# Turning the experts' h tiles on VectorE and through memory instead of on TensorE, with first products two tiles ahead

### Which function is being tuned?

```python
def _moe2_ref(x, w_gate, w1, w2):          # x 3072 x 512, w1 8 x 512 x 1024, w2 8 x 1024 x 512
    logits = x @ w_gate
    expert_idx = np.argmax(logits, axis=1)
    ...
    for e in range(E):
        mask = expert_idx == e
        xe = x[mask]
        h = np.maximum(xe @ w1[e], 0.0)
        ye = h @ w2[e]
        out[mask] = gate_w[mask, None] * ye
```

### What does the change do?

VectorE turns h of the tiles from 2 on in 32x32 blocks straight from the accumulators into `h_sb`; GpSimd stores that tile to DRAM and reads it back in four parts, which moves the blocks to their places. ScalarE then takes the relu and the upper part from `h_t`, VectorE the lower part by max and subtract. TensorE's loop has the first products of tile t+2 and then the second products of tile t, and no transposes of h. VectorE writes the result rows of a tile after lo of the next tile's h, and GpSimd sends them one turn of the loop later. The split of an expert's eight chunks is parted in two fours around the tile's other work, and each later weight chunk is loaded only when the one before it has landed.

```diff
+    h_dram = nc.dram_tensor("h_by_quadrant", [TMAX, P, EF], F32, kind="Internal").ap()
...
+        with ExitStack() as ph:
+            sb("below_ht", [P, 2 * KT * P + (WCH - 1) * CW + 3 * EF + DM], F32, ph)
+            h_t = sb("h_t", [P, 4, 2, 4, 32], F32, ph)
...
         def y_bank(t):
-            return 6 if isinstance(t, int) and t == 1 else 5
+            return 6 if isinstance(t, int) and t == 0 else 5
...
@@ -512,7 +518,12 @@
                 with sp.Fori(2, experts) as k:
                     e = load_sched(sp, R_EXP, k, 0, E - 1)
                     for c in range(WCH):
-                        sp.wait_ge(e_lo_done, upto(e_lo_done, k * WCH + (c + 1 - WCH)))
+                        parted = sp.snap(upto(e_lo_done, k * WCH + (c + 1 - WCH)), min_val=1, max_val=E * WCH)
+                        landed = sp.snap(k * 16 + 16 if c else k * 16, min_val=32, max_val=16 * E)
+                        sp.wait_ge(eraw_in[c - 1], landed)
+                        sp.sem_inc(load_go, 1)
+                        sp.wait_ge(e_lo_done, parted)
+                        sp.sem_inc(load_go, 1)
                         sp.dma_start(e_chunk(c), w_exp[bass.ds(e, 1), c].rearrange("o p n -> (o p) n")).then_inc(eraw_in[c], 16)
@@ -581,11 +592,12 @@
                 order, off = load_sched(pe, R_ORD, t, 1, E), load_sched(pe, R_OFF, t, 0, WCH)
                 pe.wait_ge(xg_lo_done, t * 2 + 1)
-                pe.wait_ge(relu_done, t)
+                pe.wait_ge(h_turned, t * 2 - 5)
                 pe.wait_ge(e_lo_done, upto(e_lo_done, order * WCH - WCH // 2))
                 half_product(off, 0, range(0, 6))
                 pe.wait_ge(xg_lo_done, t * 2 + 2)
-                half_product(off, 0, range(6, 12))
+                half_product(off, 0, range(6, 12)).then_inc(half_done, 1)
+                pe.wait_ge(h_turned, t * 2 - 4)
                 half_product(off, 1).then_inc(w1e_done, 1)
             pe.wait_ge(setup_pool, 2)
@@ -812,47 +824,29 @@
             pe.wait_ge(xg_lo_done, 5)
             half_product(0, 0, range(0, 6))
             pe.wait_ge(xg_lo_done, 6)
-            half_product(0, 0, range(6, 12))
-            half_product(0, 1).then_inc(w1e_done, 1)
+            half_product(0, 0, range(6, 12)).then_inc(half_done, 1)
+            half_product(0, 1, range(0, 6))
             transpose_x(3)
-            second_product(1, 0, range(6, EKT)).then_inc(w2e_done, 1)
+            half_product(0, 1, range(6, 12)).then_inc(w1e_done, 1)
+            second_product(1, 0, range(6, 7))
             pe.wait_ge(sched_ready, 1)
+            first_product(3)
+            second_product(1, 0, range(7, EKT)).then_inc(w2e_done, 1)
+            def finish_tile(t):
+                order, off = load_sched(pe, R_ORD, t, 1, E), load_sched(pe, R_OFF, t, 0, WCH)
+                pe.wait_ge(y_done, upto(y_done, t))
+                pe.wait_ge(e_lo_done, upto(e_lo_done, order * WCH))
+                pe.wait_ge(h_lo_done, upto(h_lo_done, t * 2 + 2))
+                second_product(t, off).then_inc(w2e_done, 1)
             before_last, last_tile = tiles_less(pe, 2), tiles_less(pe, 1)
             with pe.Fori(2, before_last) as t:
-                pe.wait_ge(relu_done, t + 1)
-                pe.wait_ge(h_lo_done, upto(h_lo_done, t * 2))
-                transpose_h(t)
-                first_product(t + 1)
-                order, off = load_sched(pe, R_ORD, t, 1, E), load_sched(pe, R_OFF, t, 0, WCH)
-                pe.wait_ge(h_lo_done, upto(h_lo_done, t * 2 + 2))
-                pe.wait_ge(y_done, upto(y_done, t))
-                pe.wait_ge(e_lo_done, upto(e_lo_done, order * WCH))
-                second_product(t, off).then_inc(w2e_done, 1)
-            t = before_last
-            pe.wait_ge(relu_done, t + 1)
-            pe.wait_ge(h_lo_done, upto(h_lo_done, t * 2))
-            transpose_h(t)
-            first_product(last_tile)
-            order, off = load_sched(pe, R_ORD, t, 1, E), load_sched(pe, R_OFF, t, 0, WCH)
-            pe.wait_ge(h_lo_done, upto(h_lo_done, t * 2 + 2))
-            pe.wait_ge(y_done, upto(y_done, t))
-            pe.wait_ge(e_lo_done, upto(e_lo_done, order * WCH))
-            second_product(t, off).then_inc(w2e_done, 1)
-            t = last_tile
-            pe.wait_ge(relu_done, t + 1)
-            pe.wait_ge(h_lo_done, upto(h_lo_done, t * 2))
-            transpose_h(t)
-            order, off = load_sched(pe, R_ORD, t, 1, E), load_sched(pe, R_OFF, t, 0, WCH)
-            pe.wait_ge(y_done, upto(y_done, t))
-            pe.wait_ge(e_lo_done, upto(e_lo_done, order * WCH))
-            pe.wait_ge(h_lo_done, upto(h_lo_done, t * 2 + 1))
-            second_product(t, off, range(0, 4))
-            pe.wait_ge(h_lo_done, upto(h_lo_done, t * 2 + 2))
-            second_product(t, off, range(4, EKT)).then_inc(w2e_done, 1)
+                first_product(t + 2)
+                finish_tile(t)
+            finish_tile(before_last)
+            finish_tile(last_tile)
         @block.scalar
@@ -934,13 +928,21 @@
                     act.wait_ge(tx_done, t * 2 + 2)
                     act.activation(xg_hi[:].rearrange("p k t -> p (k t)"), PS[:, x_halves(t)[0], :], ACT.Copy).then_inc(xg_hi_done, 2)
                     return
+                if not isinstance(t, int) or t > 2:
+                    act.wait_ge(w1e_done, t)
                 for c in range(2):
                     act.wait_ge(tx_done, t * 2 + (c + 1))
                     act.activation(xg_hi[:, 2 * c:2 * c + 2].rearrange("p k t -> p (k t)"),
                                    x_half(t, c), ACT.Copy).then_inc(xg_hi_done, 1)
-            def upper_h(t):
+            def upper_h(t, landed=None):
                 hi = h_tiles(t)[0]
+                if not early_tile(t):
+                    act.wait_ge(h_in, landed if landed is not None else t * 64 - 64)
+                    for c in range(2):
+                        act.activation(hi[:, 4 * c:4 * c + 4].rearrange("p k (i b) -> p k i b", i=4),
+                                       h_t[:, :, c].rearrange("p i k b -> p k i b"), ACT.Relu).then_inc(h_hi_done, 1)
+                    return
                 for c in range(2):
                     act.wait_ge(th_done, t * 2 + (c + 1))
                     act.activation(hi[:, 4 * c:4 * c + 4].rearrange("p k t -> p (k t)"), PS[:, h_banks(t)[c], :],
@@ -1034,21 +1036,28 @@
             relu(1)
             upper_h(1)
             upper_x(2)
-            relu(2)
             upper_x(3)
+            def halves(t):
+                upper_x(t + 2)
+                act.wait_ge(w2e_done, upto(w2e_done, t))
+                upper_h(t)
             act.wait_ge(sched_ready, 1)
             last_tile = tiles_less(act, 1)
+            landed = tiles_less(act, 2) * 64
             with act.Fori(2, last_tile) as t:
-                act.wait_ge(w2e_done, upto(w2e_done, t))
-                upper_h(t)
                 nxt = load_sched(act, R_SPLIT, t, 0, E - 1)
                 with act.If(nxt > 0):
-                    split_expert(nxt)
-                relu(t + 1)
-                upper_x(t + 2)
+                    act.wait_ge(w1e_done, t)
+                    split_expert(nxt, range(0, KT))
+                    halves(t)
+                    split_expert(nxt, range(KT, WCH))
+                with act.Else():
+                    halves(t)
             act.wait_ge(w2e_done, upto(w2e_done, last_tile))
-            upper_h(last_tile)
+            upper_h(last_tile, landed)
         @block.vector
@@ -1179,11 +1188,32 @@
             def lower_h(t):
                 hi, lo = h_tiles(t)
+                if not early_tile(t):
+                    dve.wait_ge(h_hi_done, t * 2 + 2)
+                    for i in range(4):
+                        tokens = slice(32 * i, 32 * i + 32)
+                        last = dve.scalar_tensor_tensor(lo[:, :, tokens], h_t[:, i].rearrange("p c k b -> p (c k) b"), 0.0,
+                                                        hi[:, :, tokens].bitcast(F32), ALU.max, ALU.subtract)
+                    last.then_inc(h_lo_done, 2)
+                    return
                 for c in range(2):
                     dve.wait_ge(h_hi_done, t * 2 + (c + 1))
                     dve.tensor_tensor(lo[:, 4 * c:4 * c + 4].rearrange("p k t -> p (k t)"), PS[:, h_banks(t)[c], :],
                                       hi[:, 4 * c:4 * c + 4].rearrange("p k t -> p (k t)").bitcast(F32),
                                       ALU.subtract).then_inc(h_lo_done, 1)
+            def turn_h(t):
+                parts = h_sb[:].rearrange("p (j c n) -> p j c n", j=4, c=2)
+                if not isinstance(t, int) or t > 2:
+                    dve.wait_ge(h_out, t * 16 - 32)
+                for c in range(2):
+                    if c == 0:
+                        dve.wait_ge(half_done, t - 1)
+                    else:
+                        dve.wait_ge(w1e_done, t + 1)
+                    dve.transpose(parts[:, :, c].rearrange("p j (k b) -> p j k b", k=4),
```

(54 more changed lines are left out.)

### Where does the old version spend its time?

The page is one execution under the profiler, slowest core; times in us unless marked ns, Lnnn a source line. Parts: engine busy times, 40 slices in busy tenths (PEclk is TensorE's granted clock), DMA queues, the critical chain, the costliest instruction groups (busy, mean ns, idle before and its releaser), DMA issues. The chain is left out here.

```text
span 986.7 us, 19282 instructions
## 1 busy us (share of the span) xinstructions
PE 969.8 (98%) x5928; PEld 790.3 (80%) x5929; DVE 642.2 (65%) x1095; ACT 584.3 (59%) x1250; POOL 466.2 (47%) x496
## 2 busy tenths in 40 slices
PE   7999999999999999999999999999999999999997
PEld 5787777888888888788888888887888888888886
DVE  4787788867876787687768778864633634536332
ACT  5899778766766776676767767842523424325221
POOL 2696355444564465447445645633333333335332
PEclk8999999999999999999999999999999999999999
DMA  8999613940792097029200121204741511511111
GB/s 295 341 398 380 251 43 125 365 153 1 242 355 87 0 344 253 0 88 351 73 0 32 40 89 43 75 22 147 218 148 47 213 45 45 206 45 42 33 43 37
DMA packets 60191, 141.02 MB, mean 143 GB/s; under 512 B 6695, under 2 KB 12455, under 8 KB 60144
## 3 DMA queue, kind: packets, MB, share of 16 engines
q1 hardware_dynamic: 51120, 119.06, 34.7%
q0 software_dynamic: 8720, 21.31, 7.0%
q10 hardware_dynamic: 304, 0.04, 0.0%
HBM read 68.85 MB, written 72.32 MB: 143 GB/s over the span
## 5 line engine op out<-in xcount | busy, mean ns | idle before, releaser
L533 PE MATMUL PS<-xs,weights 128*128 (+1 forms) x1152 | 280.8, 392 | 0.0
L1512 POOL TENSOR_TENSOR g_lo<-g_sb,g_hi 128x512 fp32r<-128x512 f32 x96 | 124.9, 1301 | 263.8 <-ACT g_hi L1000 263.8
L533 PEld LDWEIGHTS PS<-xs,weights 128*128 128x128 f32 x1152 | 213.7, 188 | 43.9
L692 PE MATMUL PS<-weights,g_hi 128*128 128x512 f32 x768 | 238.0, 391 | 1.5 <-POOL g_lo L1512 0.9
L692 PEld LDWEIGHTS PS<-weights,g_hi 128*128 128x128 f32 x768 | 143.1, 188 | 35.1 <-issue 3.1
L692 PE MATMUL PS<-weights,g_lo 128*128 128x512 f32 x384 | 149.5, 389 | 0.0
L981 ACT ACTIVATE b_ln<-PS,cf 128x512 f32<-128x512 f32 x96 | 66.0, 687 | 130.7 <-PE PS L533 130.4
L567 PE MATMUL PS<-weights,xg_hi 128*128 (+1 forms) x432 | 136.1, 396 | 2.1 <-DVE xg_lo L1169 1.6
L576 PE MATMUL PS<-weights,h_hi 128*128 (+1 forms) x432 | 133.5, 390 | 1.4 <-DVE h_lo L1184 1.4
L1515 POOL TENSOR_TENSOR den<-den,b_r 128x512 f32<-128x512 f32 x96 | 128.0, 1333 | 3.7 <-ACT b_r L1008 3.4
L1220 DVE SCALAR_TENSOR_TENSOR den<-den,b_r 128x512 f32<-128x512 f32 x96 | 66.0, 688 | 76.6 <-POOL den L1515 76.5
(11 more groups left out here) (215 smaller groups left out, 1519.8 us busy)
## 6 DMA issues: line engine op xcount, KB each, us to landing
rows_by_expert<-pad_rows SPq DMA_DIRECT2D x16, 1799.0 KB, 20.9
e_raw<-w_exp SPq DMA_DIRECT2D x34, 512.0 KB, 6.1
qk<-qk_all SPq DMA_DIRECT2D x32, 420.0 KB, 5.9
rows_by_expert<-pad_rows SPq DMA_DIRECT2D x8, 1542.0 KB, 20.7
vw<-v_all SPq DMA_DIRECT2D x32, 384.0 KB, 6.0
rows_by_expert<-pad_rows SPq DMA_DIRECT2D x8, 1285.0 KB, 18.8
w_raw<-w_mlp SPq DMA_DIRECT2D x16, 512.0 KB, 6.2
pad_rows<-rows_by_expert POOLq DMA_DIRECT2D x100, 64.0 KB, 2.2
```

The source lines that it names most:

```text
L533: last = pe.matmul(PS[:, H_BANK + f % 2, :], w[:, wp], rhs, start=k == 0, stop=k == 3 * KT - 1)
L692: last = pe.matmul(PS[:, ACC_BANK + s, :], gp[:, f % 2, s * P:(s + 1) * P], w[:, wp], start=f == 0 and k == 0, stop=f == FT - 1 and k == 2)
L1512: pool.tensor_tensor(g_lo[:, q], g_sb[:], g_hi[:, q].bitcast(F32), ALU.subtract).then_inc(g_lo_done, 1)
```

### How fast was the old version?

| | before |
|---|---|
| median of 3 runs | 984.49 us |
| profiled execution: its own time, its span | 988.54 us, 986.7 us |
| granted TensorE clock, mean | 0.994 |
| TensorE matmul busy | 969.8 us (98%) |
| VectorE busy | 642.2 us (65%) |
| ScalarE busy | 584.3 us (59%) |
| GpSimd busy | 466.2 us (47%) |

### Did it help?

New time over old: 1.0245, so slower.

The changed kernel takes 1007.44 us (median of four runs, 1004.07 to 1013.83) against 984.13 us: the ratio is 1.0245, 95% interval 1.0183 to 1.0307. It is slower by 23 us, where 12 us faster had been forecast, and outside the range.

The account below looks back on a forecast made before the run. TensorE was taken to bound the expert stage. The terms: 984.5 - 19.5 (transposes) - 1.2 (last tile) + 4 (split) + 2 (start) + 3 (GpSimd's ring) = 972.8, stated as 972 us, range 965 to 982.

Parts of the forecast that it names:

- The gain from the transposes (19.5 us): TensorE, expert tiles: transposes hold the product stream 0.78 us a tile; taking them out of 25 tiles gains 19.5 us.
- The term for GpSimd's ring (+3 us): GpSimd, per tile: its work just fits under 10.99 us, but weight chunks sharing DMA engines stretch some tiles, +3 us.
- The sum of issues and landing, 10.5 to 11 us: GpSimd, per tile: reads, row fetches, store with landing and copies take 10.2 us, with register work 10.5 to 11.
- It just fits: GpSimd's work per tile, some 10.5 to 11 us, was said to just fit under TensorE's 10.99 us.
- The strongest way to slower: GpSimd: store and reads of h land late in every tile, ring 12.1 us, about 991 us; slower overall had 0.09.
- The end: Last tile on TensorE: the change hides its wait for lo of h, a gain of 1.2 us.
- The split (+4 us): VectorE, split tiles: four chunks before the turns raise the next first product's wait to 1.5 to 2 us, four times.
- The start (+2 us): Start of the expert tiles: three matmuls no longer cover turn, hi and lo, costing 2 us.

### Why was the prediction wrong?

The main cause: with h going through memory, the pace of a tile hangs on two rings, chains of steps that come back to their own start for the next tile. GpSimd's own ring (reads of h, row fetches, store of h, its landing) took 10.92 us with no weight chunk moving, as long as a tile of products (10.9), and had no slack for a delay. A second ring, from the reads of h over VectorE's result rows to the next reads, had 1.0 us of room. Beside weight loads both were too long. The 21 tiles in the middle ran at 12.11 us each, not at about 11. With later weight loads cut to an eighth and nothing else changed, the kernel took 993.5 us and not 1007.4. With the weight loads left as they are, two orders changed (VectorE's result rows ahead of lo of h, the store of h ahead of the row fetches) brought it to 992.2 us. Buffers of its own for the last tile but one brought it to 985.6 us, and the split of an expert's weights, moved behind VectorE's turns of h and spread over two tiles, to 974.9 us.

- **The gain from the transposes (19.5 us) was right in size.** In the kernel before, leaving six of the eight transposes out shortened an ordinary tile from 11.80 to 11.15 us, 0.11 us each, and a tile of the changed kernel without weight loads took 10.9 us. The time with the six left out fell by only 9.5 us, in part because the tiles with a weight split then waited 1.35 to 1.48 us for VectorE and not 0.40: a faster TensorE meets the next engine.

- **The term for GpSimd's ring (+3 us) is the step that failed, in size.** The sum of issues and landing, 10.5 to 11 us, was right for quiet tiles: 10.92 us measured. "It just fits" was read as almost no cost, with the store's landing priced at 3.6 us. Beside weight loads 5.0 to 6.0 us passed in four tiles from the end of the store's issue to the reads that wait for it (3.15 us in quiet), and the reads of h, on which the second ring hangs, landed up to 6.0 us after issue. Chunks were being loaded for some 96 of the 254 us of the 21 tiles, and the tiles there took 11.8 to 13.5 us. With later weight loads cut to an eighth the reads landed within 3.6 us, and 14 us came back. Not all of the loss is traffic: GpSimd stood still for 2.61 us between two issues with no chunk moving, and that tile took 13.6 us. In the fastest variant (974.9 us) the same gap of 2.62 us cost TensorE nothing.
 The strongest way to slower had named this mechanism, at 12.1 us a tile and 991 us in all, and slower got a chance of 0.09 only. That the middle did run at 12.1 us a tile is in part luck: it is the mean of tiles between 10.8 and 14.0 us, not late in every tile; the start and the end came on top.
 The Trainium skill, "DMA: Bandwidth & Descriptors", section "Anatomy of one DMA — SWDGE (gpsimd) path", gives 2.0 us plus the bytes over 436 GB/s for one transfer. That is 3.2 us as an estimate for the 512 KB store. The quiet trace is near it: GpSimd went on 3.15 us after the end of the issue, and VectorE, which waits for the same store, 2.9 us after its start (947.11 to 950.04); beside weight loads that time no longer holds, by the landings above. The section "Queues, rings and completion order" of the same page of the Trainium skill says that each DMA engine takes turns between the queue rows that have work. The traces fit that, but do not show it.

- **The second ring was missed.** The prediction added up the work that GpSimd issues, but not the ring that leaves GpSimd: reads of h, upper part, lower part, result rows, their send, next reads. The change lengthened it by putting lo of h ahead of the result rows, and TensorE's largest sum of waits after the change was on those rows (17.6 us in ten tiles). With the rows first again the kernel took 1001.6 us; with the store of h issued before the row fetches, which shortens GpSimd's ring, 997.4 us; with both 992.2 us and no wait for the rows.

- **The end had the wrong sign.** A gain of 1.2 us was booked for the last tile. The new order of products puts the last two tiles' second products side by side over one h buffer: waits of 5.3 and 2.9 us, and then a lower granted clock (0.67 on average for 9 us), against one wait of 1.2 us before. The end lost some 10 us. The buffer accounts for 2.9 us of each wait; in the first the late reads of h and the result rows did the rest, and with the two orders changed it fell to 2.94 us. Own buffers for the last tile but one, together with a last turn that no longer fetches a tile that is never used, gave 6.6 us back.

- **The split (+4 us) was named and too small.** Four chunks ahead of the turns hold up the next first product. Moved behind them and spread over two tiles, the split gave 10.7 us back. The terms themselves were not long: a turn of half of h took 0.68 us and not 1.1. What was left out is that by the program's order everything behind the split on VectorE, down to the store of h, starts late as well; how much each part cost was not separated.

- **The start (+2 us) was too small.** About 8 us were lost up to tile 2's rows, with a wait of 3.6 us for the result rows behind the first h from memory. Issuing that store earlier in the fastest variant changed nothing measurable (975.7 us against 974.9), since another wait took its place. What it would take to remove these waits stays open; 975 us is still about 10 us above 985.8 - 19.5 - 1.2 = 965.

- **The pacing, which the prediction left without a price, helped.** Each later weight chunk is loaded only when the one before it has landed. Without that the changed kernel took 1017.0 us, and the fastest variant 986.8 and not 974.9 us.

### What carries over to other kernels?

Before a transpose is moved from the engine that bounds the kernel to a path through memory, write down every ring that the data goes round, across all engines, and compare each with the tile time under the traffic of the busiest stretch, not in quiet; a ring equal to the tile time passes on every delay. Then look at the last turns of the loop, where work that covered a wait has run out. Orders on an in-order queue can't be judged one at a time: here two reorderings gained 15 us together, and a third that looked as good, the next reads of h ahead of the send of the result rows, lost 28 on top, because it uncovered the landing of those rows.

### What did the hardware show unexpectedly?

- The same 4 MB of weights for an expert cost more as a burst than spread out: without pacing the kernel lost 7 to 10 us, and its fastest variant 12 us. In the first of these single reads of h took up to 8.5 us to land (6.0 paced, 3.6 with an eighth of the bytes); in the second they landed within 5.6 us, and it was the result rows that GpSimd waited for, 18.1 us in all and not 6.2.
- GpSimd stood still for 2.2 to 2.7 us between two DMA issues, twice in every run with h through memory; nothing in the traces says why.
- VectorE's transpose of 128x512 float32 took 0.68 us out of the accumulators (two in 1.31 us) but 1.09 us out of SBUF, with patterns that differ too, so that the cause isn't settled.
- Short idle stretches near the end cost twice: after 5.32 us of waiting, 24 products took 8.5 us and not 5.45, at a granted clock of 0.67 on average; after 2.94 us, with two orders changed, they took 7.3 us.
